# Intermediate rows turned by 32x32 blocks and sent through memory, with the first layer's products a full tile ahead of the second's

**Profiler page.** How to read it: one execution, slowest core, us unless ns; L and a number is a source line. 1 busy time by engine, 2 the same in 40 slices (tenths; PEclk the granted TensorE clock), 3 DMA queues, 4 the chain that set the end, 5 groups by cost and what they waited for, 6 DMA issues and landing times.

```text
span 1312.2 us, 20850 instructions
## 1 busy us (share of the span) xinstructions
PE 1305.5 (99%) x6950; PEld 1152.5 (88%) x6950; DVE 915.6 (70%) x2165; ACT 790.1 (60%) x1777; POOL 363.5 (28%) x330
## 2 busy tenths in 40 slices
PE   9999999999999999999999999999999999999999
PEld 8998999999998999999899999988887888888887
DVE  5767979798897979789797978867649763233232
ACT  4766858677675858677585867745448652222222
POOL 6223323232333323233342424211121111111111
DMA  7432313131131303122131313143629631111110
GB/s 286 148 130 82 113 35 111 29 121 49 53 113 37 112 27 124 45 66 100 41 109 41 109 45 100 34 144 85 245 93 331 237 123 40 48 40 40 47 40 27
DMA packets 61578, 124.66 MB, mean 95 GB/s; under 512 B 11848, under 2 KB 20296, under 8 KB 61360
## 3 DMA queue, kind: packets, MB, share of 16 engines
q1 hardware_dynamic: 44496, 88.98, 20.7%
q10 hardware_dynamic: 10880, 20.97, 4.6%
q0 software_dynamic: 6112, 13.56, 3.3%
HBM read 99.14 MB, written 27.08 MB: 96 GB/s over the span
## 4 chain that ended last, share of the span: by engine, by line
PE 98%; DVE 1%; ACT 0%; POOL 0%; issue 0%; DVEq 0%; ACTq 0%
PE h_ps L765 31%; PE y_ps L780 30%; PE h_ps L877 13%; PE y_ps L891 13%; PE pair_ps L746 4%; PE pair_ps L728 2%; PE pair_ps L885 2%; PE t_ps L735 1%; PE t_ps L863 1%; PE h_ps L681 0%; PE pair_ps L716 0%; PE pair_ps L689 0%; PE y_ps L707 0%; PE pair_ps L707 0%; PE pair_ps L946 0%
## 5 line engine op out<-in xcount | busy, mean ns | idle before, releaser
L765 PE MATMUL h_ps<-rows_t_hi,weights_lo 128*128 128x384 f32 (+1 forms) x772 | 261.1, 338 | 0.2 <-DVE rows_t_lo L1246 0.2
L765 PE MATMUL h_ps<-rows_t_hi,weights_hi 128*128 128x384 f32 (+1 forms) x772 | 260.4, 337 | 0.0
L765 PE MATMUL h_ps<-rows_t_lo,weights_hi 128*128 128x384 f32 (+1 forms) x772 | 259.1, 336 | 0.0
L1313 DVE SCALAR_TENSOR_TENSOR products<-scratch,wide 128x512 f32<-128x512 f32 x297 | 238.9, 805 | 7.4
L780 PE MATMUL y_ps<-weights_hi,g_lo 128*128 128x512 f32 x576 | 228.6, 397 | 1.2 <-DVE g_lo L1292 1.0
L780 PE MATMUL y_ps<-weights_lo,g_hi 128*128 128x512 f32 x576 | 226.6, 393 | 0.0
L1073 ACT ACTIVATE scratch<-h_ps 128x384 f32<-128x384 f32 x192 | 94.5, 492 | 218.8 <-PE h_ps L765 217.2
L780 PE MATMUL y_ps<-weights_hi,g_hi 128*128 128x512 f32 x576 | 225.7, 392 | 0.0
L1292 DVE TENSOR_TENSOR g_lo<-scratch,g_hi 128x384 fp32r<-128x384 f32 x192 | 123.8, 645 | 80.0 <-ACT g_hi L998 76.9
L998 ACT ACTIVATE rows_t_hi<-pair_ps 64x256 fp32r<-64x256 f32 (+2 forms) x195 | 86.1, 441 | 116.8 <-PE pair_ps L885 113.2
L765 PEld LDWEIGHTS h_ps<-rows_t_hi,weights_lo 128*128 128x128 f32 x772 | 145.2, 188 | 12.2 <-DVE rows_t_lo L1246 4.4
(11 more groups left out here) (189 smaller groups left out, 2497.1 us busy)
## 6 DMA issues: line engine op xcount, KB each, us to landing
qk_raw<-in_qk SPq DMA_DIRECT2D x60, 512.0 KB, 3.5
expert_raw<-in_w ACTq DMA_DIRECT2D x30, 512.0 KB, 6.3
expert_raw<-in_w SPq DMA_DIRECT2D x22, 512.0 KB, 6.1
out<-scratch SPq DMA_DIRECT2D x12, 768.0 KB, 3.7
x_rows<-scratch SPq DMA_DIRECT2D x12, 768.0 KB, 5.8
v_raw<-in_v SPq DMA_DIRECT2D x66, 128.0 KB, 2.1
scratch<-in_w ACTq DMA_DIRECT2D x10, 512.0 KB, 5.7
wide<-in_w_out SPq DMA_DIRECT2D x7, 512.0 KB, 5.9
```

The lines of the kernel that those rows point to most:

```text
L765: mm = pe.matmul(h_ps[f % 2][:, begin:end], w[:, f // PAIR, kt, fs], x[:, z, kt, begin:end], start=kt == 0 and n == 0, stop=kt == KT - 1 a ...
L1313: dve.scalar_tensor_tensor(products[:, :], x2_sb[:, t, :], 1.0, gate_w[:, e, :], ALU.mult, ALU.mult, accum_out=logits[:, t, e:e + 1]).then ...
```

**Timings so far.**

- median of 3 runs: 1316.68 us (1314.28 to 1318.21)
- the profiled execution: 1314.01 us, its span 1312.2 us
- busy over the span: TensorE 1305.5 us (99%), VectorE 915.6 us (70%), ScalarE 790.1 us (60%), GpSimd 363.5 us (28%)
- chain that ended last: TensorE 98%, VectorE 1%
- rectifications of half tiles (L1135): 61 recorded, two to a tile
- last split of expert weights: between 1070 and 1080 us

**Reference program.**

```python
def _moe2_ref(x, w_skip, w_gate, w1, w2):        # x 4608x512, w1 8x512x1024, w2 8x1024x512
    out = x.copy()
    xc = x[x @ w_skip > 0]
    logits = xc @ w_gate
    e_idx = np.argmax(logits, axis=1)
    probs = np.exp(logits - logits.max(-1, keepdims=True))
    probs /= probs.sum(-1, keepdims=True) + 1e-09
    gate_w = probs[np.arange(len(xc)), e_idx]
    for e in range(8):
        mask = e_idx == e
        h = np.maximum(xc[mask] @ w1[e], 0.0)
        y[mask] = gate_w[mask, None] * (h @ w2[e])
    out[x @ w_skip > 0] = xc + y
```

**Modification.** Tiles 0 to 2 and the first tile of each further expert are still turned by TensorE. For every other tile VectorE turns the half's rows in 32x32 blocks straight from PSUM, ScalarE's queue writes them to memory and reads them back in another order of blocks, ScalarE rectifies them into the high part and VectorE makes the low part in four instructions. The rows of the second layer's weights are reordered on the host to fit. TensorE's order becomes: both halves of the next tile's first layer, first half of this tile's second layer, turn the rows of the tile after the next, second half of the second layer. The weights are split in the last tile of an expert: the second layer's of the next expert, then the first layer's of the expert after it.

```diff
+    h_turned = nc.dram_tensor("h_turned", (FH, 4, 32, 4, P), F32, kind="Internal").ap()
...
+        x_next = wide[:, 3 * DM:4 * DM]
+        h_blocks = wide[:, 4 * DM:4 * DM + F].rearrange("p (f n) -> p f n", f=FH)
+        h_moved = wide[:, 4 * DM + F:4 * DM + 2 * F].rearrange("p (f n) -> p f n", f=FH)
...
+        def by_lane(a):
+            return a.rearrange("p (b i q) -> p q b i", q=4, i=32)
...
+        def by_blocks(a):
+            return a.rearrange("p b (a j) -> p a b j", j=32)
...
+        def next_jobs(e):
+            jobs = [(e + 1, j) for j in range(EXPERT_JOBS // 2, EXPERT_JOBS) if SOON <= e + 1 < E]
+            return jobs + [(e + 2, j) for j in range(EXPERT_JOBS // 2) if SOON <= e + 2 < E]
...
-            def last_tile(k, e, par, next_par):
-
-                turn_h(k, 0)
-                weights_by(e, EXPERT_JOBS // 2)
-                up(par, 1)
-                turn_rows(k + 1)
-                weights_by(e, EXPERT_JOBS)
-                pe.wait_ge(hl_done, 2 * k + 1)
-                pe.wait_ge(y_ready, 16 * k + 32)
-                down(par, range(1))
-                turn_h(k, 1)
-                down(par, range(1, ET // 2))
-                pe.wait_ge(hl_done, 2 * k + 2)
-                down(par, range(ET // 2, ET))
-                first_half(k + 1, next_par)
-
-            def expert_tile(k, e, par, next_par, last=False):
-
-                turn_h(k, 0)
-                weights_by(e, EXPERT_JOBS // 2)
-                up(par, 1)
-                turn_rows(k + 1)
+            def first_down(k, e, par):
                 weights_by(e, EXPERT_JOBS)
                 pe.wait_ge(hl_done, 2 * k + 1)
                 pe.wait_ge(y_ready, 16 * k + 32)
                 down(par, range(ET // 2))
-                turn_h(k, 1)
-                if last:
-                    weights_by(e + 1, EXPERT_JOBS // 4)
-                first_half(k + 1, next_par)
+            def second_down(k, par):
                 pe.wait_ge(hl_done, 2 * k + 2)
                 down(par, range(ET // 2, ET))
+            def both_up(k, e, par, new):
+                pe.wait_ge(xl_done, k + 1)
+                for f in range(FH):
+                    if new:
+                        weights_by(e, EXPERT_JOBS // 4 * (f + 1))
+                    pe.wait_ge(blocks_ready, 2 * k + f - 1)
+                    up(par, f)
+            def next_tile(k, e, par):
+                both_up(k + 1, e, par, False)
+                first_down(k, e, par)
+                turn_rows(k + 2)
+                second_down(k, par)
+            def last_tile(k, e, par):
+                if e + 1 < E:
+                    both_up(k + 1, e + 1, 1 - par, True)
+                first_down(k, e, par)
+                if e + 1 < E:
+                    turn_rows(k + 2)
+                    turn_h(e + 3, 0)
+                second_down(k, par)
+                if e + 1 < E:
+                    turn_h(e + 3, 1)
...
-            down(0, range(ET // 2, ET))
+            down(0, range(ET // 2, ET * 3 // 4))
+            turn_h(2, 0)
+            up(1, 1)
+            turn_rows(3)
+            down(0, range(ET * 3 // 4, ET))
+            turn_h(2, 1)
...
-                act.activation(h_rows, h_ps[f][:, :], ACT.Relu).then_inc(relu_done, 1)
...
+                act.activation(by_lane(h_blocks[:, f, :]), in_order(h_ps[f][:, :]), ACT.Relu).then_inc(relu_done, 1)
+            def write_h(k, f):
+                act.wait_ge(blocks_ready, 2 * k + f + 1)
+                act.dma_start(h_turned[f].rearrange("a i q n -> (a i) (q n)"), h_blocks[:, f, :]).then_inc(h_written, 16)
+            def read_h(k, f):
+                act.wait_ge(hl_done, 2 * k + f - 1)
+                act.wait_ge(h_written, 32 * k + 16 * f + 16)
+                act.dma_start(h_moved[:, f, :].rearrange("p (a n) -> p a n", a=4),
+                              h_turned[f].rearrange("a i q n -> (i q) a n")).then_inc(h_back, 16)
+            def hi_of_moved(k, f):
+                act.wait_ge((ey_half, ey_done)[f], k)
+                act.wait_ge(h_back, 32 * k + 16 * f + 16)
+                act.activation(by_blocks(HH[:, 4 * f:4 * f + 4, :]), in_blocks(h_moved[:, f, :]),
+                               ACT.Relu).then_inc(hh_done, 1)
...
+            def next_tile(k):
                 copy_next(k + 1)
...
+                write_h(k + 1, 0)
+                read_h(k + 1, 0)
+                write_h(k + 1, 1)
+                read_h(k + 1, 1)
+                hi_of_moved(k + 1, 0)
+                hi_of_x(k + 2)
+                hi_of_moved(k + 1, 1)
+            def last_tile(k, e):
+                copy_next(k + 1)
+                jobs = next_jobs(e)
+                def split_next(begin, end):
+                    for n, (expert, j) in list(enumerate(jobs))[begin:end]:
+                        split2(expert, 1 - expert % 2, j)
+                        if n >= LAG:
+                            load_behind(*jobs[n - LAG])
+                split_next(0, 1)
                 relu2(k + 1, 0)
...
+                split_next(1, 3)
+                relu2(k + 1, 1)
+                split_next(3, 5)
+                hi_of_x(k + 2)
+                split_next(5, 6)
+                hi_of_h(e + 3, 0)
+                split_next(6, 8)
+                hi_of_h(e + 3, 1)
+                return jobs[-LAG:]
...
+            def turn_blocks(k, f):
+                dve.wait_ge(eh_done, 2 * k + f + 1)
+                dve.wait_ge(h_written, 32 * k + 16 * f - 16)
+                dve.transpose(h_blocks[:, f, :], h_ps[f][:, :]).then_inc(blocks_ready, 1)
+            def lo_of_moved(k, f):
+                dve.wait_ge(hh_done, 2 * k + f + 1)
+                blocks = h_moved[:, f, :].rearrange("p (a b j) -> p b a j", a=4, j=32)
+                for b in range(4):
+                    hi, lo = (w[:, 4 * f + b, :].rearrange("p (a j) -> p a j", a=4) for w in (HH, HL))
+                    last = dve.scalar_tensor_tensor(lo, blocks[:, b, :, :], 0.0, hi.bitcast(F32), ALU.max, ALU.subtract)
+                last.then_inc(hl_done, 1)
+            def no_trip(k, tiles=1):
+                if not (isinstance(k, int) and k == 0):
+                    dve.wait_ge(blocks_ready, 2 * k)
+                    dve.wait_ge(h_written, 32 * k)
+                    dve.wait_ge(h_back, 32 * k)
+                dve.memset(tiles_f[:, 0:1], 0.0).then_inc(blocks_ready, 2 * tiles)
+                dve.memset(tiles_f[:, 1:2], 0.0).then_inc(h_written, 32 * tiles)
+                dve.memset(tiles_f[:, 2:3], 0.0).then_inc(h_back, 32 * tiles)
...
+            def next_tile(k):
                 stage_records(k + 1)
                 renew_records(k + 1)
...
+                turn_blocks(k + 1, 0)
+                turn_blocks(k + 1, 1)
+                lo_of_moved(k + 1, 0)
+                lo_of_x(k + 2)
                 finish(k)
                 take_rows(k + 1)
+                lo_of_moved(k + 1, 1)
+            def last_tile(k, e):
+                if e + 1 == E:
+                    finish(k)
+                    return
+                jobs = next_jobs(e)
+                def split_next(begin, end):
+                    for expert, j in jobs[begin:end]:
+                        split2(expert, 1 - expert % 2, j)
+                no_trip(k + 1)
+                stage_records(k + 1)
+                renew_records(k + 1)
+                split_next(0, 6)
+                lo_of_x(k + 2)
+                split_next(6, 7)
+                lo_of_h(k + 1, 0)
+                split_next(7, 8)
+                finish(k)
+                take_rows(k + 1)
+                lo_of_h(k + 1, 1)
...
+            ends += read_ends(4, E)
+            no_trip(0, 3)
+            lo_of_h(2, 0)
+            lo_of_x(3)
             finish(1)
...
+    w2 = inputs["moe2_w2"]
+    experts = w2.shape[0]
...
-        "w2": plain(inputs["moe2_w2"]),
+        "w2": plain(w2.reshape(experts, -1, 4, 4, 32, h * d).transpose(0, 1, 3, 4, 2, 5).reshape(w2.shape)),
```

More of the change, by code:

```diff
@@ L181, in chunked_attention_moe @@
         w_out_lo = WL[1][:, :].rearrange("p (t n) -> p t n", t=FT)
-        wide_free = 3 * DM + F // FH
         raw2 = [expert_raw[:, n * STAGE:(n + 1) * STAGE] for n in range(4)]
@@ L189, in chunked_attention_moe, with in_order, in_blocks @@
         y_rows = wide[:, 2 * DM:3 * DM]
-        h_rows = wide[:, 3 * DM:3 * DM + F // FH]
-        x_next = wide[:, wide_free:wide_free + DM]
+        x_next = wide[:, 3 * DM:4 * DM]
+        h_blocks = wide[:, 4 * DM:4 * DM + F].rearrange("p (f n) -> p f n", f=FH)
+        h_moved = wide[:, 4 * DM + F:4 * DM + 2 * F].rearrange("p (f n) -> p f n", f=FH)
+        assert 4 * DM + 2 * F <= (E + 1) * DM and F == FH * 512
+        def by_lane(a):
+            return a.rearrange("p (b i q) -> p q b i", q=4, i=32)
+        def in_order(a):
+            return a.rearrange("p (q b i) -> p q b i", q=4, i=32)
+        def by_blocks(a):
+            return a.rearrange("p b (a j) -> p a b j", j=32)
+        def in_blocks(a):
```

(102 more changed lines are left out.)

**Outcome.** Change in run time: +2.0%.

| | before | after |
|---|---|---|
| median | 1315.48 us (4 runs) | 1341.55 us (1340.68 to 1342.62, 4 runs) |
| ratio | | 1.0197 (95% interval 1.0175 to 1.0218) |
| span of the profiled execution | 1312.2 us | 1340.9 us |
| TensorE busy | 1305.5 us (99%) | 1295.5 us (97%) |

What follows compares the result with a forecast made beforehand. TensorE was taken to bound the experts' stage: a tile period of 11.8 us in place of 12.3 over 21 tiles gains some 11 us, waits where experts change add 3 us, sum -8 us, so 1308 us, range 1298 to 1323 us.

Steps and rivals of the forecast that it cites:

- What TensorE is spared: In each further tile of the experts' stage, two transpose groups leave TensorE's queue: 0.88 us each, 18.5 us at most.
- The count: 61 recorded rectifications, two to a tile, give about 31 tiles; ten keep their transposes, so 21 lose two groups each.
- The transfers: Write and read of a half tile, 256 KB each: 5.6 us together, somewhat quicker than the 6.0 us of similar transfers.
- The step that failed first: In tiles with the round trip, the period is about 11.8 us in place of 12.3, some 11 us gained over 21.
- this path: From first half's end to row split: block turn, write, read, high part, low part, row split; 3.4 us beside the transfers.
- The step that failed worst: Where experts of one tile follow each other, three added fills and weights wanted earlier make TensorE wait 3 us in all.
- fuller engines: Where experts of one tile follow each other, VectorE is 97% busy and the DMA engines 99%; part of the 3 us.
- The strongest way to the other side: In the round trip, short pieces make write and read 3.5 us each: period 13.1 us, kernel 1336 us; slower given 0.23.

**Why the prediction was wrong.**

The prediction said 1308 us, faster; the kernel took 1341.55 us, 2% slower, outside the range.

**The main cause is the round trip of the half tiles through memory, and in it the order of ScalarE's instructions.** With the write and the read taken out and all else left the kernel took 1311.0 us, 30.5 us less than after. With only the read of half 1 put behind the high parts of half 0 and of the rows it took 1322.9 us: 18.6 us of the loss of 26.1 us are that one place in the order. In the long run (18 tiles of two long experts) a tile took 12.27 us before, 12.68 us after, 11.88 us with the read moved and 11.42 us with no trip, in the mean.

**What TensorE is spared: right.** Two groups of four transposes at 0.44 us each, 0.88 us, were to go from each further tile. Without the trip the mean tile of the long run fell by 12.27 - 11.42 = 0.85 us, and a plain tile of it from 12.33 to 11.37 us, 0.96 us. The count was one too high: the 61 rectifications are 30 tiles and one half made for nothing after the last one, so 20 tiles and not 21 take the trip, as the 40 writes of half tiles in the profile after show.

**The transfers: sized right.** 5.6 us were forecast for write and read together; they are 2.6 and 2.8 us, 5.4 us, in the long run. As the Trainium skill says in DMA: Bandwidth & Descriptors, section "Anatomy of one DMA — SWDGE (gpsimd) path", a transfer has about 2.0 us of fixed cost whatever its size, most of it until the write is confirmed, and the rest is bytes over 436 GB/s. By that, an estimate from the page, 256 KB take 2.6 us; that is for another way of issuing than ScalarE's queue, and the trace has 2.6 us for the write and 2.8 us for the read, so it agrees.

**The step that failed first: that the tile's period is the sum of this path, 11.8 us.** The prediction set the time that TensorE has products for against the sum of block turn, write, read, high part, low part and row split, and counted these for half 0 alone. In ScalarE's order the read of half 1 stands between, and it waits until the write of half 1 has landed: the read of half 0 was issued at 1210.15 us, its high part started at 1214.12 us, right behind the issue of the other read at 1213.66 us. TensorE stood 0.79 us at the next tile's first product, and 13.5 us in all from 1130 to 1330 us. With that read moved these waits were 2.3 us and the sum holds: 11.88 us against 11.8 us. The durations of the path were forecast well; what stands ahead of its steps in the same queue was missing.

**The step that failed worst: 3 us for the stretch in which experts change.** From the 3rd to the 11th tile 18.8 us were lost. The prediction named fuller engines as the reason; in fact, from 1000 to 1010 us, VectorE was less busy than before (7.75 of 10 us in place of 9.70) and so were the DMA engines (83% in place of 99%). Two things are slow there. With the write and the read left out the stretch lost 8.1 us, so 10.7 of the 18.8 us come with the trip: behind three weight loads 6.6 us passed from the issue of its write to that of its read, in place of 2.3 us in the long run. With half of the weight bytes it was 2.0 us there, and that tile took 12.1 us in place of 16.1. The other 8.1 us stay without the trip, and there TensorE waited six times, 10.2 us, for the gather of the next rows.

What changed for the gather is how long it has before TensorE needs it. Before, the gather of the next rows was issued at 1205.62 us and the row transposes that need it came at about 1214.6 us: 9 us. After, it is issued at 1207.34 us and the transposes come at 1212.28 us: 4.9 us, since the rows are wanted a tile earlier while they can be fetched only once the tile before has handed its row buffer on. On a quiet memory the gather lands in 3.8 us, which still fits. Among the weight loads it took 6.4 us before, unnoticed, as it had 8.3 us there (issued at 994.88, transposes at 1003.15 us). After, it took 5.2 us, and at its worst it was issued at 1016.12 us with TensorE ready at 1018.43: 2.3 us. TensorE waited for it six times, 13.3 us, in the 160 us of that stretch. The loads of ScalarE's queue delay GpSimd's gather, although the two are issued by different engines: with half of the weight bytes the gather landed in 3.9 us in place of 5.2 (medians, 980 to 1030 us), the kernel took 1332.1 us, and three experts of one tile each 15.3, 14.7 and 14.7 us in place of 16.1, 15.9 and 16.2. The Trainium skill has this in DMA: Bandwidth & Descriptors, section "Issuing engines are not separate DMA queues": transfers of ScalarE, SyncE and GpSimd run on the same 16 DMA engines and interleave. The traces agree: the gather takes 3.8 us in the long run, 5.2 us among the loads, and 7.8 us in a variant that issued it earlier, at 997.73 us, half a microsecond behind the issue of two of them (997.23 us).

**That the gather's wait sets the distance of experts of one tile is shown; that its removal would pay is not.** Three rearrangements of splits, finish, loads and first layer, all on the kernel with the read moved, left the second and the third of these three distances at 15.25 us or more. In the last of these kernels (1336.1 us), with nothing else changed but TensorE not waiting for the gather, the three fell from 13.8, 15.8 and 17.2 us to 13.4, 13.8 and 13.8 us. But the time stayed, at 1336.6 us: the five tiles behind them took 6.0 us more. The tile with the next round trip was no shorter without the gather's wait, since the trip behind the weight loads took no less time (6.2 us from the issue of its write to that of its read, 5.8 us with the wait). TensorE then waited 5.63 us in one piece, and the 12 products behind took 4.7 us in place of 2.8, at a granted clock of 0.81 to 0.85 in that stretch in place of 1.00. The same came twice more, 5.3 us for 12 products each time in place of 2.9. So a wait was taken away in front of a longer one, and behind the longer one TensorE's granted clock was low.

**The strongest way to the other side had the wrong mechanism.** It was put at 1336 us by a write and a read of 3.5 us each. The time is near by luck: in the long run they took 2.6 and 2.8 us.

**Smaller terms.** The prediction had no term for the fixed start, which costs 5.2 us, nor for the last tile, which gives 2.9 us back. ScalarE's rectification with reordered columns takes 1.10 us in place of 0.60 us; with it written in plain order the kernel with the read moved was not faster (1325.9 against 1322.9 us), so it doesn't set the pace.

**What stays open.** Without any trip the stretch of changing experts still takes 109.9 us against 101.8 us before. TensorE's waits for the gather in that trace, 10.2 us, would cover that, but a kernel with neither trip nor gather wait wasn't run, and neither was one with a fourth row buffer, which might give the gather its time back. Why the gather lands no sooner when it is issued earlier is not shown either.

**What to carry to other kernels.**

Count a round trip through memory by everything that stands ahead of its steps in the issuing engine's order, not by its own steps alone: a wait for one half's write in front of the other half's copy cost 18.6 us, as much as the transposes saved (20 tiles at 0.88 to 0.96 us). And when products are moved a tile ahead, go through every transfer that feeds them and hold the time from its issue to its new need against its latency among the heaviest loads; a transfer that made nobody wait before may have lost half of its time. If undoing one wait leaves the distance between tiles where it was, look for a transfer that gets slower when it is issued earlier; and if the distance shrinks and the whole time doesn't, look for a longer wait behind, and at the clock there.

**What the runs showed of the hardware.**

After some waits of 3 us TensorE is slow for a while. In the kernel after, behind a wait of 2.95 us for the gather:

```profile
1021.38 1.11 PE L890 MATMUL t_ps<-ident,wide 128*128 128x128 f32 x4 [2.95 <-DMA wide<-x_rows,records_held]
1022.28 1.06 PE L912 MATMUL pair_ps<-ident,wide 128*128 128x128 f32 x4
1023.00 0.78 PE L918 MATMUL y_ps<-weights_hi,rows_t_lo 128*128 128x512 f32 x1
1023.57 0.63 PE L918 MATMUL y_ps<-weights_lo,rows_t_hi 128*128 128x512 f32 x1
1024.00 0.51 PE L918 MATMUL y_ps<-weights_hi,rows_t_hi 128*128 128x512 f32 x1
1024.35 0.40 PE L918 MATMUL y_ps<-weights_hi,rows_t_lo 128*128 128x512 f32 x1
```

Four transposes take 1.11 us in place of 0.60 us and the next products start 0.57, 0.43 and 0.35 us apart; from 1024.35 us on they are back at 0.23 us. The granted clock of that stretch is below full:

```profile
1020.00:1030.00 10.00, 8.62 (x38) 7.40 (x39) 8.15 (x11) 5.72 (x8) 0.00 (x0) 0.83 0.83 262
```

A mean of 0.83 is a third of the stretch at 1.2 GHz and the rest at 2.4 GHz. In the kernel before, every stretch from 950 to 1110 us had 1.00. But the length of the wait doesn't settle it. One tile earlier a wait of 3.09 us was followed by transposes and products at full speed, and the granted clock from 1000 to 1020 us is 1.00:

```profile
1005.68 0.66 PE L890 MATMUL t_ps<-ident,wide 128*128 128x128 f32 x4 [3.09 <-DMA wide<-x_rows,records_held]
1006.17 0.60 PE L912 MATMUL pair_ps<-ident,wide 128*128 128x128 f32 x4
1006.52 0.47 PE L918 MATMUL y_ps<-weights_hi,rows_t_lo 128*128 128x512 f32 x1
```

Held against each other, the two show the price: from these transposes to the start of the fourth product 2.97 us in place of 1.62, so the slow clock cost 1.35 us beyond the wait. Behind each wait of 5.63 us, in the kernel in which TensorE doesn't wait for the gather, 12 products cost 1.9 to 2.4 us more.

The block turn of VectorE out of PSUM takes 0.72 us for 128x512 elements, as long as a subtraction of that size (0.69 us), so it costs VectorE nothing out of the ordinary. As the Trainium skill says in VectorE: DVE Perf Modes, section "The three transpose paths", it turns 32x32 blocks only; this kernel pays for the rest of the transpose with the trip.
